# A first tile of 256 tokens instead of 512, with half-size attention units ahead of it

**Trace summary.** One profiled execution on the slowest core, in us unless ns is written; L12 is line 12 of the kernel. 1 busy time (PEld: TensorE's weight loads), 2 busy tenths in 40 slices (PEclk: granted clock), 3 DMA queues, 4 the chain that ended last, 5 costly groups with the idle time before them and its releaser, 6 DMA issues.

```text
span 835.0 us, 12107 instructions
## 1 busy us (share of the span) xinstructions
PE 828.2 (99%) x4997; PEld 694.8 (83%) x4997; DVE 537.7 (64%) x882; ACT 350.0 (42%) x592; POOL 6.2 (1%) x10
## 2 busy tenths in 40 slices
PE   8999999999999999999999999999999999999998
PEld 6888888888998888888888888888888888888896
DVE  6756653335546343345558888878787779777876
ACT  4534342223323222334454545544454446444553
POOL 2000000000000000000000000000000000000000
PEclk9999999999999999999999999999999999999999
DMA  9542211001111100012220000100010000000010
GB/s 336 182 125 86 94 39 38 13 26 38 40 39 38 38 14 1 1 45 85 98 76 1 26 25 1 51 0 1 1 51 1 1 1 25 26 1 1 1 51 25
DMA packets 16966, 36.42 MB, mean 44 GB/s; under 512 B 1680, under 2 KB 7568, under 8 KB 16912
## 3 DMA queue, kind: packets, MB, share of 16 engines
q1 hardware_dynamic: 16496, 35.26, 12.5%
q10 hardware_dynamic: 416, 0.39, 0.1%
HBM read 30.93 MB, written 4.72 MB: 43 GB/s over the span
## 4 chain that ended last, share of the span: by engine, by line
PE 98%; DMA 1%; DVE 0%; SPq 0%; issue 0%; DVEq 0%
PE pre L447 16%; PE pre L449 16%; PE pre L448 16%; PE sums L467 8%; PE sums L468 8%; PE sums L469 8%; PE sums L488 8%; PE sums L483 8%; PE sums L484 8%; PE pre L399 1%; PE pre L369 1%; PE pre L381 1%; DMA acts<-qk_dram 1%; PE pre L525 0%; PE pre L413 0%; PE pre L419 0%
## 5 line engine op out<-in xcount | busy, mean ns | idle before, releaser
L447 PE MATMUL pre<-x_hi,up_hi 128*128 128x512 f32 (+1 forms) x632 | 233.8, 370 | 0.0
L449 PE MATMUL pre<-x_hi,up_lo 128*128 128x512 f32 (+1 forms) x632 | 232.4, 368 | 0.0
L448 PE MATMUL pre<-x_lo,up_hi 128*128 128x512 f32 (+1 forms) x632 | 232.3, 368 | 0.0
L852 DVE SCALAR_TENSOR_TENSOR area<-area,s_col 128x512 f32<-128x512 f32 (+1 forms) x80 | 55.9, 698 | 194.1 <-ACT area L654 193.9
L654 ACT ACTIVATE area<-pre 128x512 f32<-128x512 f32 (+1 forms) x80 | 44.3, 553 | 226.3 <-PE pre L449 224.7
L449 PEld LDWEIGHTS pre<-x_hi,up_lo 128*128 128x128 f32 x632 | 119.2, 189 | 19.9
L447 PEld LDWEIGHTS pre<-x_hi,up_hi 128*128 128x128 f32 x632 | 119.1, 189 | 19.8 <-ACT area L654 0.3
L448 PEld LDWEIGHTS pre<-x_lo,up_hi 128*128 128x128 f32 x632 | 119.2, 189 | 19.6
L467 PE MATMUL sums<-g_hi,down_hi 128*128 128x512 f32 (+1 forms) x320 | 119.3, 373 | 0.0
L469 PE MATMUL sums<-g_hi,down_lo 128*128 128x512 f32 (+1 forms) x320 | 117.9, 368 | 0.0
L468 PE MATMUL sums<-g_lo,down_hi 128*128 128x512 f32 (+1 forms) x320 | 117.8, 368 | 0.0
(11 more groups left out here) (83 smaller groups left out, 859.0 us busy)
## 6 DMA issues: line engine op xcount, KB each, us to landing
area<-qk_dram SPq DMA_DIRECT2D x16, 512.0 KB, 3.6
area<-w_in_dram SPq DMA_DIRECT2D x12, 512.0 KB, 3.5
area<-w_out_dram SPq DMA_DIRECT2D x10, 512.0 KB, 3.3
out_dram<-acts SPq DMA_DIRECT2D x16, 256.0 KB, 2.2
area<-v_dram SPq DMA_DIRECT2D x15, 256.0 KB, 3.9
acts<-w_out_dram SPq DMA_DIRECT2D x6, 512.0 KB, 5.3
acts<-w_in_dram SPq DMA_DIRECT2D x4, 512.0 KB, 5.6
acts<-qk_dram SPq DMA_DIRECT2D x2, 512.0 KB, 5.6
```

Of the source, the lines that this page charges most:

```text
L447: nc.tensor.matmul(y, w_hi, xh, start=d == 0, stop=False)
L448: nc.tensor.matmul(y, w_hi, xl, start=False, stop=False)
L449: last = nc.tensor.matmul(y, w_lo, xh, start=False, stop=d == KD - 1)
L852: nc.vector.scalar_tensor_tensor(out=h, in0=h, scalar=s_col[:, 0:1], in1=h, op0=ALU.mult, op1=ALU.mult).then_inc(gate_done, 1)
```

**Old kernel.**

| what | before |
|---|---|
| TensorE busy | 828.2 us (99%) |
| VectorE busy | 537.7 us (64%) |
| ScalarE busy | 350.0 us (42%) |
| GpSimd busy | 6.2 us (1%) |
| granted clock of TensorE | 0.999 of full |
| waits of TensorE on other engines and transfers, in all | 3.1 us, all before 15 us |
| DMA in the first 23.74 us | 340 GB/s, engines busy 0.96 of the time |
| one unit of attention on TensorE in the chain | 0.62 us scores, 0.44 us transposes, 0.62 us values |
| start to start of the 512-column matmuls | 0.23 us |

**Reference program.**

```python
# q, k, v: (4, 8, 576, 64); chunks of 64 positions, each attends to itself alone
scores = scale * q_c @ k_c.T;  scores -= max(scores)
attn = exp(scores);  attn /= sum(attn) + 1e-9
x = (attn @ v_c)                      # as 2304 tokens x 512 features
h = x @ w_in;   r = maximum(h, 0);  g = s * r * r + b;  x = g @ w_out      # 512 -> 2048 -> 512
h = x @ w_in2;  g = h * tanh(where(h > 20, h, log1p(exp(h))));  y = g @ w_out2
```

**Patch.** The first tile has 256 tokens and the other four 512. The four early units cover 256 tokens each, so half of the data, rows, transposes and matmuls; 16 units of full size follow. In the second layer the tile of 256 tokens is again the last one. The values of the first four full units are stored by ScalarE instead of VectorE. The low part of the first weight piece is made half by VectorE and half by GpSimd. The load of unit 3's queries and keys is issued ahead of the first weight piece. Holding products go from 9, 5, 13 and 2 to 7, 3, 6 and none. The early units have arrays of their own in HBM.

```diff
@@ -24,13 +24,13 @@
 PIECES = KF // 2
 SCALE = 1.0 / HEAD_DIM ** 0.5
 EPS = 1e-9
-WARM_UP = 9
+WARM_UP = 7
 LAG1, LAG2 = 2, 3
-TILES = [(0, 512), (512, 512), (1024, 256), (1280, 512), (1792, 512)]
+TILES = [(0, 256), (256, 512), (768, 512), (1280, 512), (1792, 512)]
 NT = len(TILES)
-LAYER2_ORDER = [0, 1, 3, 4, 2]
+LAYER2_ORDER = [1, 2, 3, 4, 0]
 MAXTOK = max(n for _, n in TILES)
...
@@ -38,13 +38,18 @@
 EARLY = KD
-assert EARLY * UNIT == TILES[0][1]
+EARLY_PAIRS = TILES[0][1] // UNIT
+UNITS = EARLY + NATT - EARLY_PAIRS
+assert EARLY_PAIRS * UNIT == TILES[0][1]
+STORED_BY_SCALAR = range(EARLY, EARLY + 4)
 W_CAP = float(np.exp(20.0) * (np.exp(20.0) + 2.0))
-VALUES_STEP = dict(zip(range(EARLY, NATT), [5, 8, 11, 14, 17, 21, 25, 29, 35, 42, 49, 53, 57, 61]))
+VALUES_STEP = dict(zip(range(EARLY, UNITS), [5, 8, 11, 14, 18, 22, 26, 30, 34, 38, 42, 46, 50, 54, 58, 61]))
+assert len(VALUES_STEP) == UNITS - EARLY
 SCORES_STEP = {k: VALUES_STEP.get(k - 1, 2) for k in VALUES_STEP}
 TRANSPOSE_STEP = {k: SCORES_STEP[k] + 2 for k in VALUES_STEP}
 SCORES_AT = {s: k for k, s in SCORES_STEP.items()}
...
@@ -292,8 +315,8 @@
             load_v(0, 0)
             load_qk(2, 2)
             load_v(1, 1)
+            load_qk(3, 3)
             load_piece(0)
-            load_qk(3, 3)
             load_v(2, 2)
             load_v(3, 3)
             load_piece(1)
...
@@ -403,20 +428,22 @@
+            first = slice(0, TILES[0][1])
             def first_steps_hi(f, d):
-                pe.wait_ge(w_split_first, 1)
+                pe.wait_ge(*(w_split_first_a if d < 2 else w_split_first_b, 1))
                 pe.wait_ge(early_hi, d + 1)
                 if d == 0:
                     pe.wait_ge(att_done, 1)
                 col = slice(f * P, (f + 1) * P)
-                nc.tensor.matmul(pre[:, f, :], up_hi[:, 0, d, col], x_hi[:, d, :], start=d == 0, stop=False)
-                nc.tensor.matmul(pre[:, f, :], up_lo[:, 0, d, col], x_hi[:, d, :], start=False, stop=False)
+                nc.tensor.matmul(pre[:, f, first], up_hi[:, 0, d, col], x_hi[:, d, first], start=d == 0, stop=False)
+                nc.tensor.matmul(pre[:, f, first], up_lo[:, 0, d, col], x_hi[:, d, first], start=False, stop=False)
             def first_steps_lo(f, d):
                 pe.wait_ge(att_done, d + 1)
                 col = slice(f * P, (f + 1) * P)
-                last = nc.tensor.matmul(pre[:, f, :], up_hi[:, 0, d, col], x_lo[:, d, :], start=False, stop=d == KD - 1)
+                last = nc.tensor.matmul(pre[:, f, first], up_hi[:, 0, d, col], x_lo[:, d, first], start=False, stop=d == KD - 1)
                 if d == KD - 1:
                     last.then_inc(pre_ready, 1)
...
@@ -528,17 +555,14 @@
             hold_clock(WARM_UP)
             att_scores(0, 0)
             att_scores(1, 1)
-            hold_clock(5)
+            hold_clock(3)
             att_scores(2, 2)
-            hold_clock(13)
+            hold_clock(6)
             pe.wait_ge(ident_done, 1)
             att_transpose(0, 0)
             att_scores(3, 3)
             att_values(0, 0)
             att_transpose(1, 1)
-            pe.wait_ge(centred, 4)
-            hold_clock(2)
             att_values(1, 1)
             first_steps_hi(0, 0)
             first_steps_lo(0, 0)
...
@@ -616,18 +640,28 @@
             def att_exp(k, which=0):
                 act.wait_ge(centred, k + 1)
-                probs = sets[which]["probs"]
+                probs = sets[which]["probs"][:, :, 0:(EARLY_PAIRS if k < EARLY else KD) * CHUNK]
                 nc.scalar.activation(probs, probs, ACT.Exp, scale=SCALE).then_inc(exp_done, 1)
             def att_copy(k, which=0):
                 act.wait_ge(transposed, k + 1)
-                nc.scalar.activation(sets[which]["probs"], att_banks[which if k < EARLY else BANKS_LATER][:, :, 256:512],
+                columns_of_half = (EARLY_PAIRS if k < EARLY else KD) * CHUNK
+                nc.scalar.activation(sets[which]["probs"][:, :, 0:columns_of_half],
+                                     att_banks[which if k < EARLY else BANKS_LATER][:, :, 256:256 + columns_of_half],
                                      ACT.Copy).then_inc(probs_t_done, 1)
+            def att_store(k):
+                act.wait_ge(att_ready, k + 1)
+                act.wait_ge(scores_ready, k + 2)
+                at = (k - EARLY + EARLY_PAIRS) * UNIT
+                dst = acts[:, :, at:at + UNIT].rearrange("p (b h) t -> p b h t", h=2)
+                nc.scalar.activation(dst, values_of(BANKS_LATER), ACT.Copy).then_inc(att_done, 1)
             def x_hi_early(k):
                 act.wait_ge(att_ready, k + 1)
-                dst = x_hi[:, k, :].rearrange("p (b h t) -> p b h t", b=2, h=2)
-                nc.scalar.activation(dst, values_of(k), ACT.Copy).then_inc(early_hi, 1)
+                dst = x_hi[:, k, 0:TILES[0][1]].rearrange("p (h t) -> p h t", h=2)
+                nc.scalar.activation(dst, early_values_of(k), ACT.Copy).then_inc(early_hi, 1)
             def y_out(T, d):
                 if d < KD - 1:
...
@@ -770,6 +806,13 @@
                 lo = lo[:, j, :, :].rearrange("p a n -> p (a n)").rearrange("p (d n) -> p d n", d=KD)
                 nc.vector.tensor_tensor(lo, raw[RAW_SLOT[i]], hi, ALU.subtract).then_inc(w_split, 1)
+            def w_lo_first():
+                dve.wait_ge(w_hi_done, 1)
+                hi = up_hi[:, 0, 0:2, :].bitcast(F32)
+                nc.vector.tensor_tensor(up_lo[:, 0, 0:2, :], raw[RAW_SLOT[0]][:, 0:2, :], hi,
+                                        ALU.subtract).then_inc(w_split_first_a, 1)
             def split_x(T):
                 for d in range(KD):
                     dve.wait_ge(x_hi_done, KD * (T - 1) + d + 1)
...
@@ -803,20 +851,25 @@
                     dve.wait_ge(probs_ready, k - EARLY + 1)
                 if k > 0:
                     dve.wait_ge(sum_done, 3 * k)
-                nc.vector.tensor_reduce(row_sum[:, :].rearrange("p (a i) -> p a i", a=2), probs, AXIS_X,
-                                        ALU.add).then_inc(sum_done, 1)
+                total, least = row_sum[:, :].rearrange("p (a i) -> p a i", a=2), eps[:, :].rearrange("p (a i) -> p a i", a=2)
+                inv = (row_inv_early[:, k, :] if k < EARLY - 1 else row_inv[:, :]).rearrange("p (a i) -> p a i", a=2)
+                if k < EARLY:
+                    probs = early_blocks(sets[which]["probs"])
+                    total, least, inv = (x[:, :, 0:EARLY_PAIRS] for x in (total, least, inv))
+                nc.vector.tensor_reduce(total, probs, AXIS_X, ALU.add).then_inc(sum_done, 1)
                 dve.wait_ge(sum_done, 3 * k + 1)
-                nc.vector.tensor_tensor(row_sum[:, :], row_sum[:, :], eps[:, :], ALU.add).then_inc(sum_done, 1)
+                nc.vector.tensor_tensor(total, total, least, ALU.add).then_inc(sum_done, 1)
                 dve.wait_ge(sum_done, 3 * k + 2)
-                inv = row_inv_early[:, k, :] if k < EARLY - 1 else row_inv[:, :]
-                nc.vector.reciprocal(inv, row_sum[:, :]).then_inc(sum_done, 1)
+                nc.vector.reciprocal(inv, total).then_inc(sum_done, 1)
             def scale_rows(k, which=0):
                 probs = sets[which]["probs"].rearrange("p a (i n) -> p a i n", i=KD)
                 inv = row_inv[:, :].rearrange("p (a i) -> p a i", a=2)
+                if k < EARLY:
+                    probs, inv = early_blocks(sets[which]["probs"]), early_rows(row_inv[:, :])
                 dve.wait_ge(sum_done, 3 * k + 3)
-                nc.vector.tensor_tensor(probs, probs, inv.unsqueeze(3).to_broadcast([P, 2, KD, CHUNK]),
+                nc.vector.tensor_tensor(probs, probs, inv.unsqueeze(3).to_broadcast(list(probs.shape)),
                                         ALU.mult).then_inc(probs_ready, 1)
             def normalise(k):
...
@@ -825,10 +878,11 @@
             def att_store(k):
                 dve.wait_ge(att_ready, k + 1)
-                if k + 1 < NATT:
+                if k + 1 < UNITS:
                     dve.wait_ge(scores_ready, k + 2)
-                dst = acts[:, :, k * UNIT:(k + 1) * UNIT].rearrange("p (b h) t -> p b h t", h=2)
+                at = (k - EARLY + EARLY_PAIRS) * UNIT
+                dst = acts[:, :, at:at + UNIT].rearrange("p (b h) t -> p b h t", h=2)
                 nc.vector.tensor_copy(dst, values_of(BANKS_LATER)).then_inc(att_done, 1)
             def y_out(T):
...
@@ -913,6 +967,7 @@
             sums_of_rows(0, 0)
             sums_of_rows(1, 1)
             centre(2, 2)
+            w_lo_first()
             centre(3, 3)
             x_lo_early(0)
             sums_of_rows(2, 2)
...
@@ -939,7 +994,7 @@
                         w_lo(SPLIT_AT[T, f])
                     if f == LAG1 - 1 and T > 0:
                         y_out(T - 1)
-                    if step in VALUES_AT:
+                    if step in VALUES_AT and VALUES_AT[step] not in STORED_BY_SCALAR:
                         att_store(VALUES_AT[step])
```

(83 more changed lines are left out.)

**Predicted.** With TensorE free of waits in the steady part, only the head and the first tile could move the end: 836.5 - 2.2 + 3.3 = 837.6 us, range 833.5 to 841.5.

**After the run.** The kernel now needs 0.74% more time.

The changed kernel took 843.09 us (median of four runs, 841.34 to 843.50) against 836.53 us before (median of four): 6.6 us more, a ratio of 1.0074 (95% interval 1.0061 to 1.0086). It is slower, and outside the range that was forecast. The profiled execution is the quickest of the four, at 841.34 us (just inside the range, which ended at 841.5 us), with a span of 839.5 us against 835.0 us before; the other three had spans of 840.8 to 841.5 us and mean granted clocks of 0.995 to 0.997. So 4.5 us can be read from the profile, and about 2 us lie between executions.

The account below looks back on a forecast made before the run.

Parts of the forecast that it names:

- The loss in the first tile: First tile: transposes wait for VectorE, 0.7 us for each of three units and about 1.5 us for the first; 3 to 3.6 us.
- nearly full and uneven: VectorE in the first tile: over three steps about 9.6 us against TensorE's 10.3 us; the normalising step 4.1 against 2.88 us.
- The gain in the head: First 24 us, TensorE waiting for loads and other engines: lost time falls from 11.5 to 9.3 us, a gain of 2.2 us.
- The bytes ahead: Head: 0.75 MB less ahead of the first weights, 2.2 us at 340 GB/s, so landing about 8.2 us instead of 10.41.
- From the landing to the third step: Head: VectorE's row work halves per unit, plus one 1.22 us weight split; landing about 8.2 us, third step near 15.5 us.
- the removal of 13 holding products: Head: taking them out was counted only in the faster case, where the head shrinks by over 3 us.
- The strongest way to the other side: Head shrinks by over 3 us while VectorE keeps up in tile 0: 833.5 us; faster by over 0.2% had chance 0.27.

**Why the prediction was wrong.**

**Main cause of the measured outcome.** The changed kernel is 6.6 us slower than before (843.09 against 836.53 us). More than half of it is an order of work on VectorE and ScalarE in the first tile: a unit's softmax stands behind a weight split in the same step, and with steps of 256 tokens (2.88 us on TensorE) that makes its transposes late. With the softmax put ahead of the split the kernel took 839.30 us, and the part of the span behind the third step of the first tile, which is where the head ends, fell from 820.9 to 817.6 us, so 3.4 us are shown to be this. The remainder of 3.2 us is mostly in the head: it is 0.8 us longer than the work taken out of it allows, and the median execution takes 1.8 us more than the profiled one, in which the clock stayed at full; three of the four had a lower mean clock.

**The loss in the first tile was forecast.** The prediction had the transposes wait about 0.7 us for each of three units and 1.5 us for the first, 3 to 3.6 us in all. The profile has periods of 11.09 us against 10.35 us with the order mended (0.74 us a unit), a wait of 1.2 us for the first unit, and 3.7 us in all. Its ground was half right. It called VectorE nearly full and uneven; VectorE was busy 9.09 us of 11.09 us, and after the reordering it did the same work in 10.35 us with no wait of TensorE. Unevenness costs here, fullness doesn't.

**The gain in the head was the step that failed.** The prediction took 2.2 us of lost time from the head, with the first weights landing at 8.2 us and the third step of the first tile at 15.5 us. In the profiled execution they were there at 9.77 us and the third step came at 18.56 us, against the 17.7 us at which it would have been even. So -2.2 us became +0.8 us, 3.0 us of the 3.4 us by which the profiled span differs from the sum. Two things lie behind it.

- *The bytes ahead were divided by the old rate.* 0.75 MB less at 340 GB/s gave 2.2 us. In the profiled execution after, the loads moved more slowly, and they are now half the size, in shorter rows. Busy time and DMA from 5 to 9 us before, and then after:

```profile
5.00:9.00 4.00, 2.85 (x101) 2.31 (x99) 3.13 (x5) 0.96 (x2) 0.00 (x0) 1.00 1.04 409
```

```profile
5.00:9.00 4.00, 4.00 (x50) 3.09 (x43) 3.55 (x12) 0.83 (x2) 1.16 (x2) 1.00 0.94 285
```

  At nearly the same busy share the engines moved 409 GB/s before and 285 GB/s after; from 0 to 9.8 us after, 2.22 MB went in 1805 packets, where before 3.25 MB went in 1064 packets up to 10.45 us. The Trainium skill, page "DMA: Bandwidth & Descriptors", section "Measured (HBM→SBUF, 128 partitions, SWDGE, issued from GpSimd)", has smaller transfers move at a lower rate (for another way of issuing them than here). By that table, the trace agrees in direction: 409 against 285 GB/s. But loads of the new sizes, in the same order, moved 257 to 339 GB/s in the same stretch of four other traces, with the weights there at 9.27 to 10.32 us, and 375 and 276 GB/s in the two with the first weights' load put ahead (7.85 and 9.34 us). So much of it varies from execution to execution. The load of the first weights was also issued later, at 4.21 instead of 3.30 us, and the DMA engines were busy for 0.51 of the first 5 us instead of 0.64. No run changed the size of these loads alone, so the size as the cause is argued and not shown.

- *From the landing to the third step the time didn't halve as assumed.* Before, it was 13.3 us. The prediction had 7.3 us, from 8.2 to 15.5 us; it was 8.8 us, and 8.8 us again in two other traces at full clock, with the weights at 9.27 and 9.34 us. ScalarE and VectorE do their work in the program's order, and on both, attention stands behind the first weights. On ScalarE it is the copy that unit 0's values need, so TensorE waited 2.1 us for it. Moving the copy ahead didn't help (842.96 us): the wait went to unit 1, whose copy was then behind the weights (2.0 us). On VectorE it is the row work of unit 3, which the change put behind VectorE's new half of the first weight split: its scores were there at 9.1 us, and VectorE stood 1.69 us for the weights and began it at 11.47 us. In all five traces with a full clock the third step comes 7.1 us behind this point. No run moved the split behind it, so what that order costs stays open. With the load of the first weights put back ahead, they landed at 7.85 us but the third step came only 0.7 us earlier, at 17.86 us: VectorE's half of the low part took 1.77 us beside GpSimd's, and holding products at half their pace put the scores of unit 3 1.0 us later.

**The clock was left out of the sum.** The prediction took the removal of 13 holding products (products on dummy data where TensorE would wait) only as a possible gain. After it TensorE is nearly idle from 9.1 to 11.2 us. The execution at full clock, 841.34 us, is inside the range that was forecast, and the three others are outside. These three had mean clocks of 0.995 to 0.997 and took 1.5 to 2.2 us more. Where a trace caught it, TensorE was busy 0.9 us of the four from 9 to 13 us, and the granted clock was then 0.5, that is the lower of its two levels (1.2 of 2.4 GHz), for some 3.4 us, and in another trace 0.50 from 12 to 18 us. In these two the third step came 8.1 and 8.6 us behind the start of unit 3's row work instead of 7.1 us, so the lower clock cost about 1.0 and 1.5 us there. The Trainium skill, page "TensorE: Matmul & The Clock Gate", section "What's actually happening", says that the throttled state is the default and activity releases it; these two traces agree, with the fall behind a nearly idle stretch. The changed kernel's own trace has such a stretch and kept the full clock, so it doesn't happen in every execution. With ten holding products in the gap the clocks were 0.999 or more in all four executions and the median 841.72 us, 1.4 us lower. With the softmax order mended as well, three of nine executions still had 0.997. Taken together, a mean clock below 0.999 was seen in 12 of 14 executions with the gap left empty, in 3 of 13 with the holding products in it, and in 4 of 11 with the first weights' load put ahead. So the fall is rarer where the gap is filled or the weights' load comes sooner. One of the four with ten holding products alone still took 843.06 us at a full clock, so how the 2 us between executions divide over the clock and the landing of the weights (7.85 to 10.32 us in seven traces) stays open.

**The strongest way to the other side** was a head shortened by 3 us with VectorE keeping up (833.5 us). Neither half came. With the softmax ahead of the split and the first weights' load put back ahead the kernel took 837.59 us, which is 5.5 us less than the changed kernel and still 0.16% above before (0.04 to 0.28%).

**What to carry to other kernels.**

When a step gets half as long, the work that hangs on it is checked by its latest moment in the step, not by its sum: here an engine with 2 us free in 11 us made another wait 0.74 us, and a change of order alone gave it back. Work that waits for a late load holds what stands behind it on its engine, though that needs nothing of the load. When loads are cut in half, take their rate from rows of loads of the new size, from more than one execution, and reckon the bytes ahead with that. A gap in TensorE's work can cost twice, once as the wait and once as a lower clock behind it; a fixed number of holding products fills it only if the clock they run at is the one they were counted for.

**What the runs showed of the hardware.**

Of two engines' operations on the same weights, the one that began second was held up. Half of the first low part (128x512) took VectorE 0.69 us when it began 0.04 us ahead of GpSimd, whose half then took 1.77 us; in the one trace in which GpSimd began 0.04 us ahead, it took 1.26 us and VectorE 1.77 us. The Trainium skill, page "SBUF — State Buffer", section "🔬 SBUF: two separate sides", says that the port pair the two share is a lock, which the first holds for the whole instruction. The trace agrees: whichever began second took 1.77 us.

The same six holding products of 384 columns took 1.31, 1.54 or 2.29 us in different executions at 7 us, though the granted clock is printed as 1.00 there; the seven at the very start took 2.61 us in all of them. The weight loads of such products follow each other at 0.32 us in the slow case, as at the very start, and at 0.16 us in the fast one:

```profile
6.95 1.78 PEld L552 LDWEIGHTS pre<-g_hi 128*128 128x128 f32 x6
```

```profile
7.05 0.99 PEld L552 LDWEIGHTS pre<-g_hi 128*128 128x128 f32 x6
```

The first is the trace with the first weights' load put ahead, the second that with ten more holding products. Less the last load's own 0.19 us, five spacings take 1.59 and 0.80 us. That is a factor of two, the ratio of the clock's two levels, where the mean printed for both stretches is 1.00; so for a few us the spacing tells more than the printed mean.
